# Two matrix layers behind a gated scan: from interleaved layers on 384-token tiles to one layer after the other on 1024-token tiles with seven block products

## What was changed

Layer one is computed for all tokens, and then layer two. Layer one works on stages of 448, 512 and five times 1024 tokens, layer two on five stages of 1024 and one of 960; a stage has 8 units, each of 256 hidden columns (two chunks, e = 0 and 1). In the first two stages (`plain_up`) the first product is as before. In all others a unit's first product is a 2 x 2 block product (two halves of the hidden columns, two halves of the inputs, two halves of the tokens) made from seven products of 128x128 by 128x512 blocks with sums of blocks as operands (`PRODUCTS`, forms S1 to S4 of the weights, T1 to T4 of the tokens), in place of eight. Each is 3 matmuls of 512 columns, so a unit has 21; some land on others in PSUM, and the partial results that are needed twice are copied to SBUF by ScalarE (`keep_product`) and added by VectorE (`add_second_chunk`, `add_first_chunk`) into H, which is now in SBUF. The second products of the units before (24 matmuls of 512 columns) stand between them.

Layer one's output goes to the chip's memory (`store_middle`) and is loaded again per stage (`load_middle`). Layer two's weights are split and summed by GpSimd during layer one, put to memory, and loaded over layer one's. In layer two GpSimd makes the sums of the token blocks (4 per stage) and the split of two of them; the other five blocks are split by ScalarE and VectorE in the last unit of the stage before (`single_high`, `single_low`). Layer two's function is a clip to [-1, 1] (VectorE), a square of half of it plus a half (ScalarE) and max(h, 1) times that (VectorE), each 1024 wide. Its output has features on the partitions; ScalarE copies it from PSUM (`take`), VectorE transposes it in 32x32 blocks (`turn`), and it is stored in pieces of 32 features. The diff, cut to its core:

```diff
-TILE = 384
...
+SUB = 512
+SIZES1 = [448, 512] + [1024] * 5
+SIZES2 = [1024] * 5 + [960]
...
+PASSES = ((HI, HI), (LO, HI), (HI, LO))
+A21, A11, A22, A12, S1, S2, S3, S4 = range(8)
+B12, B11, B22, B21, T1, T2, T3, T4 = range(8)
+SINGLES = (B11, B21, T1, T2, T4)
+PRODUCTS = ((BANK_A, A11, B11, True), (BANK_B, A12, B21, True), (BANK_D, S1, T1, True), (BANK_A, S2, T2, False),
+            (BANK_C, A22, T4, True), (BANK_D, S4, B22, False), (BANK_A, S3, T3, False))
...
+            def load_middle(stage, stored):
+                n = size(stage)
+                sp.wait_ge(s_middle, 16 * tiles_before(stored))
+                sp.wait_ge(s_single, len(SINGLES) * (stage - 2))
+                if stage - 1 < STAGES1:
+                    sp.wait_ge(s_double, 2 * (stage - 2))
+                else:
+                    sp.wait_ge(s_double2, 2 * (stage - STAGES1))
+                sp.dma_start(V[:, 0:KH * n].rearrange("p (k n) -> p k n", k=KH),
+                             middle[:, :, STARTS[stage]:STARTS[stage] + n].rearrange("k p n -> p k n")
+                             ).then_inc(s_loaded, 16)
...
+            for stage in range(STAGES1, STAGES):
+                before = 4 * (stage - STAGES1)
+                pool.wait_ge(s_loaded, 16 * (stage - STAGES1 + 1))
+                nc.gpsimd.tensor_tensor(block_of(stage, T3), block_of(stage, B22), block_of(stage, B12), ALU.subtract
+                                        ).then_inc(s_sums2, 1)
+                nc.gpsimd.tensor_tensor(block_of(stage, T1), block_of(stage, B12), block_of(stage, B11), ALU.subtract
...
+                pool.wait_ge(s_product, len(PRODUCTS) * (last_unit(stage - 2) - PLAIN + 1))
+                for i, b in enumerate(DOUBLES):
+                    nc.gpsimd.tensor_copy(v_form(stage, HI, b), block_of(stage, b)).then_inc(s_double2_high, 1)
+                for i, b in enumerate(DOUBLES):
+                    pool.wait_ge(s_double2_high, 2 * (stage - STAGES1) + i + 1)
+                    nc.gpsimd.tensor_tensor(v_form(stage, LO, b), block_of(stage, b), v_form(stage, HI, b).bitcast(f32),
+                                            ALU.subtract).then_inc(s_double2, 1)
...
+            def keep_product(u, bank, at, product):
+                w = width(u // PAIRS)
+                act.wait_ge(s_product, len(PRODUCTS) * (u - PLAIN) + product)
+                nc.scalar.activation(keep[:, at, 0:w], U[:, bank, 0:w], ACT.Copy).then_inc(s_kept, 1)
...
+            def bend(u, e):
+                act.wait_ge(s_clip, chunk(u - SECOND, e))
+                nc.scalar.activation(square_of(u, e), square_of(u, e), ACT.Square, bias=half[:, 0:1], scale=0.5
+                                     ).then_inc(s_square, 1)
...
+            for u in range(SECOND, UNITS + 2):
+                s, j = u // PAIRS, u % PAIRS
+                live = u < UNITS
+                ahead = s + 1
+                if live:
+                    keep_product(u, BANK_A, KEEP_M1, 1)
+                if u == SECOND:
+                    leaky(u - 1, 1)
+                elif u - 1 < UNITS:
+                    bend(u - 1, 1)
+                if live:
+                    keep_product(u, BANK_D, KEEP_M5, 3)
...
+                if SECOND < u <= UNITS:
+                    g_high(u - 1, 0)
+                if u <= UNITS:
+                    g_high(u - 1, 1)
+                if live:
+                    keep_product(u, BANK_A, KEEP_U2, 4)
+                if u > SECOND + 1 and j == 1:
+                    take(s - 1, 0)
+                    take(s - 1, 1)
+                if live and j == 7 and ahead < STAGES:
+                    for i in (0, 1, 2):
+                        single_high(ahead, i)
+                if live:
+                    keep_product(u, BANK_A, KEEP_U3, 7)
...
+                if live and j == 7 and ahead < STAGES:
+                    for i in (3, 4):
+                        single_high(ahead, i)
+                if live:
+                    bend(u, 0)
...
+            def add_second_chunk(u):
+                w = width(u // PAIRS)
+                dve.wait_ge(s_g, chunk(u - 1, 0))
+                dve.wait_ge(s_product, len(PRODUCTS) * (u - PLAIN) + 6)
+                dve.wait_ge(s_kept, 4 * (u - PLAIN) + 3)
+                nc.vector.tensor_tensor(by_halves(h_of(u, 0)), U[:, BANK_D:BANK_B + 1, 0:w],
+                                        keep[:, KEEP_U2:KEEP_M1 + 1, 0:w], ALU.add).then_inc(s_sum, 1)
...
+            def clip(u, e):
+                dve.wait_ge(s_sum, 2 * (u - PLAIN) + e + 1)
+                if u > SECOND:
+                    dve.wait_ge(s_bent, chunk(u - 1 - SECOND, e))
+                nc.vector.tensor_scalar(square_of(u, e), h_of(u, e), -1.0, 1.0, ALU.max, ALU.min).then_inc(s_clip, 1)
+            def quadratic(u, e):
+                h = h_of(u, e)
+                dve.wait_ge(s_square, chunk(u - SECOND, e))
+                nc.vector.scalar_tensor_tensor(out=h, in0=h, scalar=1.0, in1=square_of(u, e),
+                                               op0=ALU.max, op1=ALU.mult).then_inc(s_bent, 1)
+            def g_low(u, e):
+                dve.wait_ge(s_g_high, chunk(u, e))
+                nc.vector.tensor_tensor(g_of(u, e, LO), h_of(u, e), g_of(u, e, HI).bitcast(f32), ALU.subtract
+                                        ).then_inc(s_g, 1)
...
+            for u in range(SECOND, UNITS + 1):
+                s, j = u // PAIRS, u % PAIRS
+                ahead = s + 1
+                live = u < UNITS
+                last = live and j == 7 and ahead < STAGES
+                if live:
+                    add_second_chunk(u)
+                g_low(u - 1, 1)
+                if live:
+                    add_first_chunk(u)
+                if last:
+                    for i in (0, 1, 2):
+                        single_low(ahead, i)
+                if live:
+                    clip(u, 0)
+                    clip(u, 1)
+                if last:
+                    for i in (3, 4):
+                        single_low(ahead, i)
+                if live:
+                    quadratic(u, 0)
+                    quadratic(u, 1)
+                    g_low(u, 0)
+                if s > STAGES1 and j in (2, 3):
+                    turn(s - 1, 2 * (j - 2))
+                    turn(s - 1, 2 * (j - 2) + 1)
+            for i in range(4):
...
+                for i, (wp, vp) in enumerate(PASSES):
+                    mm = nc.tensor.matmul(U[:, bank, 0:w], w_form(j, wp, a), v_form(stage, vp, b),
+                                          start=fresh and i == 0, stop=i == 2, skip_group_check=True)
+                mm.then_inc(s_product, 1)
...
+            for u in range(PLAIN, UNITS + 2):
+                stage, j = u // PAIRS, u % PAIRS
+                early, late = ((u - 1, 0), (u - 1, 1)) if u <= SECOND else ((u - 2, 1), (u - 1, 0))
+                has_early = u != SECOND + 1
+                live = u < UNITS
+                if live:
+                    if stage == PLAIN_STAGES:
+                        pe.wait_ge(s_ws, j + 1)
+                    if stage == STAGES1:
+                        pe.wait_ge(s_w2_up[j], 16)
+                    if u == PLAIN:
+                        pe.wait_ge(s_leaky, chunk(u - 1, 1))
+                    else:
+                        pe.wait_ge(s_sum, 2 * (u - PLAIN))
+                    product(u, 0)
+                    product(u, 1)
+                    product(u, 2)
+                if has_early:
+                    down_first(*early)
+                if live:
+                    pe.wait_ge(s_kept, 4 * (u - PLAIN) + 1)
+                    product(u, 3)
+                    product(u, 4)
+                    pe.wait_ge(s_kept, 4 * (u - PLAIN) + 2)
+                    product(u, 5)
+                if has_early:
+                    down_second(*early)
+                if live:
+                    pe.wait_ge(s_kept, 4 * (u - PLAIN) + 3)
+                    product(u, 6)
+                if late[0] < UNITS:
+                    down(*late)
```

More of the change, by code:

```diff
@@ L57 @@
[L57 to L82, removed]
@@ L85, in size @@
[L85 to L105, removed]
+PAIRS = HIDDEN // (2 * P)
+SUB = 512
@@ new lines, with size, width, halves @@
+RAW = 3
+W2_FIRST, W2_STEP = 2, 3
+G_RING2 = 3
+COLD1, COLD2 = 12, 24
+def size(stage):
+    return SIZES[stage]
+def width(stage):
+    return SIZES[stage] if SIZES[stage] <= SUB else SIZES[stage] // 2
+def halves(stage):
+    return size(stage) // width(stage)
+def banks(stage):
+    return [(d, h) for d in range(KH) for h in range(halves(stage))]
+def tiles_before(stage):
+    return sum(len(banks(s)) for s in range(stage))
+def chunk_end(u, e):
+    s, j = u // PAIRS, u % PAIRS
+    return 2 * PAIRS * tiles_before(s) + (2 * j + e + 1) * len(banks(s))
@@ new lines, in _ @@
+            sp.dma_start(rows[:, :], lower_bound.rearrange("(k p) -> k p", p=P)).then_inc(s_rows, 16)
+            load_first(sp, f_logit, stage_f, s_f0)
+            for pair in range(RAW):
```

(25 more changed lines are left out.)

1190 lines of the change are left out of this document (719 added, 471 removed).

## The program it belongs to

```python
sig = 1 / (1 + exp(-f_logit)); f = lower_bound + (1 - lower_bound) * sig
for t in range(6080): h = f[t] * h + (1 - f[t]) * x[t]; y[t] = h     # x, f_logit: 6080 x 256
h = y @ w1_in;  g = maximum(0.01 * h, h);            z = g @ w1_out     # 256 x 2048, 2048 x 256
h = z @ w2_in;  g = where(h >= 1, h, where(h <= -1, 0, (h + 1)**2 / 4)); out = g @ w2_out
```

## The kernel as it stood

| | before |
|---|---|
| device time, median of 3 runs | 1105.98 us (1102.6, 1105.98, 1106.28) |
| span of the profiled execution (first to last instruction) | 1101.2 us |
| the profiled execution's own time | not given; the runs lie 1.4 to 5.1 us above its span |
| TensorE busy | 1078.7 us, 98% |
| VectorE busy | 813.1 us, 74% |
| ScalarE busy | 577.0 us, 52% |
| GpSimd busy | 42.7 us, 4% |

### Its profile

The page is one execution under the profiler, slowest core; times in us unless marked ns, Lnnn a source line. Parts: engine busy times, 40 slices in busy tenths (PEclk is TensorE's granted clock), DMA queues, the critical chain, the costliest instruction groups (busy, mean ns, idle before and its releaser), DMA issues.

```text
span 1101.2 us, 18595 instructions
## 1 busy us (share of the span) xinstructions
PE 1078.7 (98%) x6156; PEld 1041.4 (95%) x6156; DVE 813.1 (74%) x1542; ACT 577.0 (52%) x1210; POOL 42.7 (4%) x40
## 2 busy tenths in 40 slices
PE   4899999999999999999999999999999999999998
PEld 3899999999999999999999999999999999999997
DVE  5877777777777777777777777777777777777675
ACT  4545555555555555555555555555555555555453
POOL 5540000000000000000000000000000000000000
PEclk9999999999999999999999999999999999999999
DMA  5611020010100101010010200102001010000000
GB/s 166 172 54 30 1 44 1 14 29 14 29 0 16 27 14 29 0 29 14 14 29 0 43 0 14 29 0 43 0 14 29 14 24 0 14 0 15 1 15 13
DMA packets 105878, 27.36 MB, mean 25 GB/s; under 512 B 94272, under 2 KB 104704, under 8 KB 105856
## 3 DMA queue, kind: packets, MB, share of 16 engines
q1 hardware_dynamic: 104416, 22.36, 9.6%
q0 software_dynamic: 1440, 4.72, 1.3%
HBM read 20.84 MB, written 6.23 MB: 25 GB/s over the span
## 4 chain that ended last, share of the span: by engine, by line
PE 94%; DVE 3%; DMA 1%; SPq 1%; ACT 1%; issue 1%; DVEq 0%; ACTq 0%
PE H L657 47%; PE S L670 23%; PE S L686 16%; PE S L691 8%; SPq L254 1%; DMA bound<-in_lower_bound_dram 1%; DVE W L463 1%; DVE xT L495 0%; DMA raw<-in_moe_w_out_dram 0%; ACT W L331 0%; DVE X L510 0%; DVE H L536 0%; ACT G L389 0%; DVE G L542 0%; DVE late L528 0%
## 5 line engine op out<-in xcount | busy, mean ns | idle before, releaser
L657 PE MATMUL H<-X,W 128*128 (+2 forms) x1536 | 313.1, 339 | 13.9 <-DVE G L542 5.8
L657 PE MATMUL H<-Y,W 128*128 (+2 forms) x1536 | 309.3, 336 | 0.1
L670 PE MATMUL S<-G,W 128*128 128x384 f32 (+1 forms) x1536 | 308.3, 336 | 0.7 <-DVE Y L519 0.7
L382 ACT ACTIVATE leak<-H 128x384 f32<-128x384 f32 (+1 forms) x256 | 125.0, 488 | 321.8 <-PE H L657 311.5
L657 PEld LDWEIGHTS H<-X,W 128*128 128x128 f32 x1536 | 259.5, 189 | 27.2 <-issue 6.1
L686 PE MATMUL S<-W,G 128*128 128x512 f32 x768 | 278.1, 392 | 0.0
L670 PEld LDWEIGHTS S<-G,W 128*128 128x128 f32 x1536 | 270.8, 188 | 1.1 <-DVE G L542 1.0
L657 PEld LDWEIGHTS H<-Y,W 128*128 128x128 f32 x1536 | 270.2, 188 | 1.3 <-DVE G L564 0.8
L550 DVE SCALAR_TENSOR_TENSOR quad<-quad 128x384 f32<-128x384 f32 (+1 forms) x248 | 139.9, 564 | 118.3 <-ACT quad L396 118.2
L536 DVE TENSOR_TENSOR H<-H,leak 128x384 f32<-128x384 f32 (+1 forms) x256 | 143.6, 561 | 111.9 <-ACT leak L382 110.2
L691 PE MATMUL S<-W,G 128*128 128x256 f32 x768 | 214.9, 280 | 0.0
(11 more groups left out here) (38 smaller groups left out, 235.1 us busy)
## 6 DMA issues: line engine op xcount, KB each, us to landing
out_dram<-late SPq DMA_DIRECT2D x15, 384.0 KB, 2.4
stage_f<-in_f_logit_dram SPq DMA_DIRECT2D x56, 96.0 KB, 2.8
stage_x<-in_x_dram SPq DMA_DIRECT2D x56, 96.0 KB, 2.9
late<-in_moe_w_in_dram POOLq DMA_DIRECT2D x8, 256.0 KB, 3.2
late<-in_moe_w_out_dram POOLq DMA_DIRECT2D x8, 256.0 KB, 4.4
raw<-in_moe_w_in_dram SPq DMA_DIRECT2D x7, 256.0 KB, 4.2
raw<-in_moe_w_out_dram SPq DMA_DIRECT2D x7, 256.0 KB, 4.2
stage_f<-in_f_logit_dram SPq DMA_DIRECT2D x1, 384.0 KB, 3.4
```

The costliest lines, as they stand in the source:

```text
L382: nc.scalar.activation(leak[:, 0:n], h1_bank(i, c)[:, 0:n], ACT.Copy, scale=0.01).then_inc(s_leak, 1)
L657: last = nc.tensor.matmul(bank[:, 0:n], w_in(W, a, c, k), V[:, parity(tile), b, k, 0:n], start=(k == 0 and (a, b) == PARTS[0]), stop=(k == ...
L670: last = nc.tensor.matmul(S1[:, d, 0:n], w_out(W1, a, c)[:, d * P:(d + 1) * P], G1[:, c % RING, b, 0:n], start=(c == 0 and (a, b) == PARTS ...
```

## Timing with the edit

The kernel now needs 4.4% less time.

The changed kernel takes 1055.87 us (median of 4 runs, 1055.34 to 1056.46) against 1104.84 us for the kernel before in the same series; the ratio is 0.9555, interval 0.954 to 0.9571. The profiled execution took 1056.29 us, its span is 1054.2.

What follows compares the result with a forecast made beforehand. TensorE was taken to bound the kernel: 984.8 us of its work plus start 13 and 4, stage ends 2.5, layer two 3.5 and 33, end 8.7 give a 1049.5 us span, and 4.8 more the forecast 1054; range 1020 to 1090.

Steps and rivals of the forecast that it cites:

- case b: The forecast itself among the cases: a time of 1035 to 1075 us; chance 0.5.
- TensorE's own work: All stages: 45 matmuls a full unit, 10.31 us; sum 984.8 us against 1069 before, 84 us less.
- start and plain stages: Start: 13 us to the first products, 4 more for weights and GpSimd's splits standing in VectorE's way.
- layer one's stage ends: Layer one: TensorE sets 10.31 us a unit, with 0.5 us allowed for each of five stage ends: 2.5.
- layer two's beginning and extras: Layer two: 3.5 us where it begins, plus 33 us for splits, turns and GpSimd, 6.6 in each of five stages.
- end: Behind the last block product: 19.1 us, of which 10.4 are second products already counted; 8.7 remain.
- from span to median: Whole kernel: the median lies 4.8 us above the profiled span, 1049.5 becoming 1054.
- GpSimd in layer two: Six tensor_tensor a stage stop VectorE's SBUF-only steps: between 0 and 7.3 us a stage, taken as 2.9.
- The chain of layer two: From addition to addition through VectorE and ScalarE: 10.28 us with a 1.23 clip, against TensorE's 10.31, a tie.
- (a): Layer two's extras are hidden: the 33 us become 0 to 10, time 1012 to 1035; chance 0.2.
- (c): Layer two's chain exceeds TensorE's unit everywhere: 11.2 us a unit, 43 us more, 1097; chance 0.24 for 1075 to 1100.
- (d): Gaps in layer two bring TensorE's clock to its lower level, 8.9 us more a unit; chance 0.06 for above 1111.

Runs made afterwards that it cites:

- Experiment 5: Changed kernel with one of the seven products made twice, so 48 matmuls a block unit in place of 45: 1102.81 us, 47 us more than the changed kernel.
- Experiment 3: Changed kernel with SyncE's queue reordered, weight pairs 5 to 7 ahead of the second token piece, third piece's logits earlier: 1044.45 us, 11.4 us less.
- experiment 8: Experiments 1 and 3 together, plus three token splits ahead of the last weight sums and one turn in each of four units: 1025.81 us.
- experiment 1: Changed kernel with GpSimd's six layer-two steps spread over units 1 to 6 of the stage before: 1041.39 us, 14.5 us less than the changed kernel.
- experiment 2: Changed kernel with GpSimd's sums and splits of layer two's token blocks on 8 columns in place of 512: 1040.94 us.
- experiment 4: Changed kernel with layer two's clip as a scalar_tensor_tensor with two SBUF sources: 1084.01 us, 28 us more than the changed kernel.
- experiment 6: Changed kernel without the 36 spare transposes at the start: 1053.82 us, 2 us less than the changed kernel, with overlapping ratio intervals.

## Afterwards

### Why the prediction was right, and by what errors

1054 us was forecast and 1055.87 measured; the way was right (case b), and so was the mechanism of layer two. That the number fell so close is luck: a start that was 20 us too cheap and an end 3 too cheap are nearly covered by layer two's extras, TensorE's work, layer one's stage ends and the way from span to median, which were all too dear. By its own terms, in us of span:

| term | forecast | measured | from |
|---|---|---|---|
| TensorE's own work | 984.8 | 976.8 | 10.20 and 9.77 a unit, 2.43 and 2.72 a plain pair of products |
| start and plain stages | 17 | 37.3 | first block unit at 113.87, less 79.9 of work; and 3.3 that this unit is longer than its matmuls |
| layer one's stage ends | 2.5 | 0.3 | 408.9 less 405.3, less those 3.3 |
| layer two's beginning and extras | 36.5 | 28 | stage 7: 85.28 less 78.9; four more 347.0 less 326.4; the last some 1.3 |
| end | 8.7 | 11.6 | rest of the span |
| sum | 1049.5 | 1054 | |
| from span to median | 4.8 | 1.7 | 1055.87 less 1054.2 |

**TensorE's work** was right in kind. 45 matmuls take 10.20 us, 0.2267 each; I had taken the middle of 13 to 17 ns over the columns, and 13 was right. Experiment 5 shows that the first products' saving is real, 47 us of the 60 that I had priced at TensorE's pace alone: TensorE bounds layer one wholly and layer two for the most part.

**The start** is the term that was mis-sized, by 20 us. I took 13 us for the chain to the first products (they started at 14.33) and 4 for "weights and GpSimd's splits". I had not laid out SyncE's queue: three waits of 4.0 to 4.4 us, with 2.6, 1.9 and 3.3 us lost behind them, most of it to half pace. Experiment 3 shows that the first two are orders of issue, worth 7 to 11 us; experiment 8 that a part of the third is the order of splits and weight sums.

**The end** is 2.9 us longer than forecast, 1.7 of it by the clock: the last 24 second products take 7.06 us where the 24 before took 5.39.

```profile
1039.73 7.06 PE L1044 MATMUL S<-G,W_down 128*128 128x480 f32 x24 [1.85 <-DVE G L842]
```

**From span to median** I took 4.8 us, the distance between the median of three runs and the span of another. In the later runs a time lies 1.8 to 2.0 us above the span of the same execution (3 us in two of them), which would have made the forecast 1051.

**GpSimd in layer two** was right in mechanism: 2.9 us a stage forecast, 3.1 measured (13.5 against 10.4 to 10.5), 14.5 to 15 us in all by experiments 1 and 2. The size was picked between 0 and 7.3, so its closeness is luck in part. The steps stretched are those that read only SBUF, as the earlier trace rows had it.

**The chain of layer two** came out at 10.28 us, "a tie". It failed at two places that cancel in part. The clip takes 0.69 us, not 1.23 (two in 1.28). The Trainium skill (VectorE: DVE Perf Modes, Mode 2x_2P) says that a one-source fp32 instruction in SBUF does two elements a cycle; the trace agrees, with 0.69 us against the 1.23 of two sources. And the chain itself was 0.18 short, because I let an addition follow from start to start where it waits for the reader of its buffer (experiment 4). With both, the chain is 9.92 and the slack 0.28 a unit. So the splits cost about 1.3 us a stage (a first unit of 11.1 and small rests) and not 1.83, the turns 0.8 and not 1.84.

**The rivals.** (a) did not come: the extras don't fit into the slack. (c), the chain longer than TensorE's unit throughout, is what experiment 4 makes: its 10.46 cost 28 us, so this case was one clip away. (d), the clock, came in the plain stages and at the very end, and not in between: from 522.8 to 955.03 the granted clock is 1.00, with gaps of up to 2.2 us. But layer two wasn't safe from it, as the last section shows.

### What to carry to other kernels

When TensorE's work is cut, work out the chain that passes through the other engines for one unit, with every wait for a buffer's reader at its full duration; a gap of 0.3 us between chain and unit decides how much of every extra counts. On GpSimd it was the moment that cost here, not the work: release its SBUF instructions by a semaphore at the point where VectorE reads PSUM. And lay out the DMA queue's issues as carefully as an engine's instructions: eight issues of 0.7 to 1 us each ahead of one weight load cost 7 us here (4.4 of waiting and 2.6 of half pace).

### What the runs showed of the hardware

The clip, one source in SBUF, is stopped by GpSimd too: two took 3.47 us in place of 1.28, while a VectorE addition that reads PSUM was not touched (1.22); of the 96 such additions in layer two of the kernel after not one is stretched.

In all profiles the waits of TensorE in the plain stages and ahead of the first block unit that lasted 3.35 to 4.95 us were followed by its lower level of clock, for 3.4 to 5.9 us (9 products of 512 columns in 4.18 us). With shorter waits their length alone doesn't tell: after 2.14 us (experiment 3) and 2.72 (experiment 6) the pace stayed full, after 2.27 (experiment 8) it did for a part only (nine products in 3.41 us, 2.20 at full pace). The clearest case stands at layer two's beginning, where the same wait of 2.17 us came in the kernel after and in experiment 1:

```profile
540.19 0.96 PE L1028 MATMUL U<-VF,W_up 128*128 128x512 f32 x3 [2.17 <-ACT keep L536]
540.99 2.90 PE L1044 MATMUL S<-G,W_down 128*128 128x512 f32 x12
```

```profile
538.44 0.96 PE L1037 MATMUL U<-VF,W_up 128*128 128x512 f32 x3 [2.17 <-ACT keep L545]
539.24 4.51 PE L1053 MATMUL S<-G,W_down 128*128 128x512 f32 x12
```

In the first the clock stayed, in the second twelve products took 4.51 us in place of 2.90. That or the same lower clock right behind that wait is in the profile of every experiment but the fifth, which has no such wait there; only the profile of the kernel after was spared. So what rival (d) says came in layer two too, for about 1.3 us (that unit takes 11.55 us in experiment 1, 10.25 in the kernel after). What decides between the two cases isn't shown.
